# Two of sixteen heads laid out another way at the start, fewer row moves per pair, and two steps shifted

## The edit

The two tiles `low_high` and `high_low` become one, `split`, of four slots: low q, high k, high q, low k. What stood in different tiles is now adjacent, so three moves of parts a head do instead of four, and the mask rows of the keys go for both heads at once (24 rows by two heads): 12 moves a pair instead of 16. Semaphores are kept per head, and `scores` waits for head 0's at t == 0 and for head 1's at t == 1. The mask moves now stand ahead of the wait for the values. For head 0 of pair 0 no DMA is used: GpSimd, ScalarE and VectorE copy one block of 64 partitions each, then ScalarE and VectorE two pieces of mask rows each. Head 1 of pair 0 is moved by seven DMAs from SP. The two loads of k of pair 0 and those of the projection are issued from ScalarE. The reductions for the bits' offsets stand behind VectorE's copy. Both tails move: TensorE issues them in steps 8 and 10 and VectorE reads them in steps 9 and 11.

```diff
+        split = sb("split", [P, 4, S], fp32r, att)
+        HIGH, LOW = (2, 1), (0, 3)
...
+        def part_moves(par, h):
+            own = slice(D * h, D * h + D)
+            return [(dst.bitcast(fp32), src.bitcast(fp32)) for dst, src in
+                    ((lo_hi[par][0:D, :, h], split[own, 0:2]), (lo_hi[par][D:P, :, h], split[own, 2:4]),
+                     (hi_mask[par][0:D, :, h], split[own, 1:3]))]
+        def k_mask_moves(par, heads):
+            n = heads.stop - heads.start
+            return [(hi_mask[par][D:D + 4 * BITS, 0, heads, half * HALF:(half + 1) * HALF].bitcast(fp32),
+                     mask_rows[64 + 32 * half:64 + 32 * half + 4 * BITS, None, :].bitcast(fp32)
+                     .broadcast_to([4 * BITS, n, HALF])) for half in range(2)]
...
@@ sync
-            load_qk(0, 0)
-            for h in range(2):
-                sp.dma_start(proj_in[D * h:D * h + D, :].rearrange("p (n b) -> p n b", n=2),
-                             proj[:, None, :].broadcast_to([D, 2, BITS])).then_inc(s.const_d, 16)
+            load_q(0, 0)
             load_qk(1, 1)
...
                 sp.wait_ge(s.low_ready, i * UNITS + UNITS)
-                move_parts(par)
+                move_parts(par, 0)
+                move_parts(par, 1)
+                sp.wait_ge(s.masks_done, i + 1)
+                move_masks(par)
                 sp.wait_ge(s.v_loaded, i * 16)
                 sp.wait_ge(s.pv_done, i * 2 - 2)
                 load_v(i, par)
-                sp.wait_ge(s.masks_done, i + 1)
-                move_masks(par)
...
             sp.wait_ge(s.low_ready, UNITS)
-            move_parts(0, 4)
+            move_parts(0, 1)
             sp.wait_ge(s.rows_zeroed, 1)
             sp.wait_ge(s.masks_done, 1)
-            move_masks(0, 6)
+            for dst, src in k_mask_moves(0, slice(1, 2)) + q_mask_moves(0, 1):
+                sp.dma_start(dst, src).then_inc(s.first_masks, 16)
@@ gpsimd
-            gp.wait_ge(s.low_ready, UNITS)
-            for dst, src in part_moves(0)[4:]:
-                gp.dma_start(dst, src).then_inc(s.first_moved, 16)
-            gp.wait_ge(s.masks_done, 1)
-            for dst, src in mask_moves(0)[6:]:
-                gp.dma_start(dst, src).then_inc(s.first_moved, 16)
+            gp.wait_ge(s.high_ready, UNITS)
+            gp.wait_ge(s.low_ready, 2)
+            gp.tensor_copy(lo_hi[0][0:D, :, 0], split[0:D, 0:2].bitcast(fp32)).then_inc(s.first_h0, 1)
@@ scalar
+            for h in range(2):
+                act.dma_start(k_in[:, 0, :, h, :],
+                              k_pairs[:, h:h + 1, :].rearrange("p a (j d) -> p (a j) d", j=J)).then_inc(s.k_even, 16)
+            for h in range(2):
+                act.dma_start(proj_in[D * h:D * h + D, :].rearrange("p (n b) -> p n b", n=2),
+                              proj[:, None, :].broadcast_to([D, 2, BITS])).then_inc(s.proj_loaded, 16)
             for u in range(UNITS):
                 prep_high(0, u, first_ps[u])
+            act.wait_ge(s.high_ready, UNITS)
+            act.activation(hi_mask[0][0:D, :, 0], split[0:D, 1:3].bitcast(fp32), ACT.Copy).then_inc(s.first_h0, 1)
+            act.wait_ge(s.rows_zeroed, 1)
+            act.wait_ge(s.bits_sbuf, 1)
+            for half in range(2):
+                r = 64 + 32 * half
+                act.activation(hi_mask[0][D:D + 4 * BITS, 0, 0, half * HALF:(half + 1) * HALF],
+                               bits01[r:r + 4 * BITS, :], ACT.Copy, scale=BIG).then_inc(s.first_h0, 1)
@@ vector
-                    if prev and t == TILES - 1:
-                        tail(i - 1, 0)
-                    if prev2 and t == 0:
-                        tail(i - 2, 1)
+                    if prev and t in (TILES - 3, TILES - 1):
+                        tail(i - 1, t // (TILES - 1))
...
             for u in range(UNITS):
                 prep_low(0, u, first_ps[u])
+            ve.wait_ge(s.low_ready, UNITS)
+            ve.tensor_copy(lo_hi[0][D:P, :, 0], split[0:D, 2:4].bitcast(fp32)).then_inc(s.first_h0, 1)
+            bit_offsets()
             masks(0, warm=False)
+            ve.wait_ge(s.rows_zeroed, 1)
+            for half in range(2):
+                ve.tensor_copy(hi_mask[0][D:D + 2 * BITS, 1, 0, half * HALF:(half + 1) * HALF],
+                               bits01[32 * half:32 * half + 2 * BITS, :]).then_inc(s.first_h0, 1)
@@ tensor, scores(i, t, par, warm)
+                first = isinstance(i, int) and i == 0
+                if first and t == 0:
+                    pe.wait_ge(s.first_h0, FIRST)
+                elif t == 0:
+                    pe.wait_ge(s.parts_h0, i * PARTS)
+                    pe.wait_ge(s.masks_h0, i * MASKS0)
+                elif t == 1:
+                    pe.wait_ge(s.parts_h1, i * PARTS + PARTS)
+                    if first:
+                        pe.wait_ge(s.first_masks, 4 * 16)
+                    else:
+                        pe.wait_ge(s.masks_h1, i * MASKS1)
@@ tensor, pair
-                    if prev and t == TILES - 2:
+                    if prev and t == TILES - 4:
...
-                    if prev and t == TILES - 1:
+                    if prev and t == TILES - 2:
                         tail(i - 1, 1, [(s.tail_read, i * 2 - 1)])
```

149 lines of the change are left out of this document (78 added, 71 removed).

## The program it belongs to

```python
q_bits = (np.einsum('bhsd,dk->bhsk', q, proj) > 0)       # 6 bits; k_bits alike
mask = q_bucket[:, :, :, None] == k_bucket[:, :, None, :]
scores = np.where(mask, scale * np.matmul(q, k.transpose(0, 1, 3, 2)), -1000000000.0)
attn = np.exp(scores - scores.max(-1)) ; attn = attn / (attn.sum(-1) + 1e-09)
x = np.matmul(attn, v)                                   # 1536 tokens x 512
expert_idx = np.argmax(x @ w_gate, axis=1)               # first 384 tokens of an expert are kept
out[i] = gate_w[i] * (np.maximum(x[i] @ w1[e], 0) @ w2[e])
```

## Where the time went without the edit

| | us |
|---|---|
| median of three runs | 500.86 |
| the three runs | 498.24, 500.86, 501.91 |
| the profiled execution | 498.06 |
| its span | 496.3 |
| TensorE busy | 461.8 (93%) |
| VectorE busy | 334.3 (67%) |
| ScalarE busy | 262.0 (53%) |
| GpSimd busy | 40.7 (8%) |
| TensorE's share of the chain that ended last | 81% |
| SP's queue and DMA in that chain | 3% and 2% |

### Its profile

The page is one execution under the profiler, slowest core; times in us unless marked ns, Lnnn a source line. Parts: engine busy times, 40 slices in busy tenths (PEclk is TensorE's granted clock), DMA queues, the critical chain, the costliest instruction groups (busy, mean ns, idle before and its releaser), DMA issues.

```text
span 496.3 us, 8777 instructions
## 1 busy us (share of the span) xinstructions
PE 461.8 (93%) x2988; PEld 355.2 (72%) x2989; DVE 334.3 (67%) x699; ACT 262.0 (53%) x550; POOL 40.7 (8%) x58
## 2 busy tenths in 40 slices
PE   5488899999999999999999868999999999999994
PEld 2176657667667676676767437898989898989893
DVE  2077676877777777778787475857667676868540
ACT  2066656756657656665656234645555464737330
POOL 7100000000000000000031040000000001010101
PEclk9979999999999999999999979999999999999997
DMA  5949355695656959737616037566574839294300
GB/s 134 200 105 214 75 122 125 188 216 144 155 141 191 192 147 322 164 129 164 198 67 234 1 128 255 181 235 224 190 268 147 310 106 347 99 332 112 134 1 29
DMA packets 59212, 83.44 MB, mean 168 GB/s; under 512 B 29935, under 2 KB 32751, under 8 KB 59184
## 3 DMA queue, kind: packets, MB, share of 16 engines
q1 hardware_dynamic: 56624, 75.55, 52.7%
q0 software_dynamic: 2560, 7.52, 4.4%
HBM read 47.24 MB, written 16.81 MB: 129 GB/s over the span
## 4 chain that ended last, share of the span: by engine, by line
PE 81%; DVE 5%; ACT 4%; SPq 3%; DMA 2%; issue 2%; POOL 1%; ACTq 0%; POOLq 0%; DVEq 0%
PE score_ps L1028 18%; PE score_ps L1043 18%; PE pv_ps L906 13%; PE score_ps L878 12%; PE pT_ps L891 11%; ACT probs L466 3%; PE prep_ps L848 2%; PE prep_ps L838 2%; PE prep_ps L923 1%; PE pT_ps L1013 1%; PE prep_ps L924 1%; SPq L268 1%; DVE one_negmax L619 1%; SPq L264 1%; DMA slots<-dispatch 1%
## 5 line engine op out<-in xcount | busy, mean ns | idle before, releaser
L619 DVE TENSOR_REDUCE one_negmax<-score_ps 128x1 f32<-128x768 f32 x96 | 91.5, 953 | 30.8 <-PE score_ps L878 30.2
L466 ACT ACTIVATE probs<-score_ps,exp_coef 128x768 f32<-128x768 f32 x96 | 95.4, 993 | 8.0 <-DVE exp_coef L622 7.4
L478 ACT ACTIVATE probsT<-pT_ps 128x384 f32<-128x384 f32 x96 | 47.3, 493 | 84.8 <-PE pT_ps L891 84.3
L891 PEld LDWEIGHTS pT_ps<-ident,probs 128*128 128x128 f32 x576 | 64.7, 140 | 33.1 <-issue 16.2
L891 PE MATMUL pT_ps<-ident,probs 128*128 128x128 f32 x576 | 81.2, 277 | 3.2 <-DVE probsT L632 3.0
L906 PE MATMUL pv_ps<-probsT,v_in 128*64 128x384 f32 x384 | 72.5, 499 | 0.7 <-ACT xT_half L486 0.7
L632 DVE COPY probsT<-pT_ps 128x384 f32<-128x384 f32 x96 | 53.3, 555 | 25.5 <-PE pT_ps L891 25.5
L878 PE MATMUL score_ps<-hi_mask 128*128 128x384 f32 x192 | 58.7, 387 | 11.9 <-DMA hi_mask<-mask_rows 7.3
L545 ACT ACTIVATE w_hi<-w_raw 128x512 fp32r<-128x512 f32 x64 | 40.0, 624 | 35.1 <-PE score_ps L1043 35.1
L1043 PE MATMUL score_ps<-w_hi,h_hi 128*128 128x512 f32 x128 | 51.0, 399 | 0.0
L1043 PE MATMUL score_ps<-w_hi,h_lo 128*128 128x512 f32 x128 | 50.5, 395 | 0.0
(11 more groups left out here) (131 smaller groups left out, 606.3 us busy)
## 6 DMA issues: line engine op xcount, KB each, us to landing
w_raw<-in_moe_w SPq DMA_DIRECT2D x16, 2048.0 KB, 8.5
dispatch<-zero_row SPq DMA_DIRECT2D x6, 1028.0 KB, 5.5
lo_hi<-low_high SPq DMA_DIRECT2D x15, 384.0 KB, 5.0
lo_hi<-high_low SPq DMA_DIRECT2D x15, 384.0 KB, 6.1
slots<-dispatch SPq DMA_DIRECT2D x8, 514.0 KB, 3.8
q_in<-in_q SPq DMA_DIRECT2D x32, 96.0 KB, 2.6
k_in<-in_k SPq DMA_DIRECT2D x16, 192.0 KB, 3.2
v_in<-in_v SPq DMA_DIRECT2D x8, 384.0 KB, 3.9
```

The lines of the kernel that those rows point to most:

```text
L466: act.activation(probs[:, t % NP, :].rearrange("p (a c) -> p a c", a=2), score_ps[t % 2][:, :, 0:HALF], ACT.Exp, bias=exp_coef[:, t, 1:2], ...
L478: act.activation(probsT[:, j // JH, h, JH:J, (j % JH) * P:(j % JH + 1) * P], pT_ps[1][:, 0:HALF].rearrange("p (a c) -> p a c", a=JH), ACT. ...
L619: ve.tensor_reduce(one_negmax[:, t, 1:2], score_ps[t % 2][:, :, 0:HALF], AX.XY, ALU.max, negate=True).then_inc(s.max_done, 1)
L891: last = pe.transpose(pT_ps[bank_n][:, a * P:(a + 1) * P], probs[:, t % NP, kt * P:(kt + 1) * P], ident[:])
```

## Timing with the edit

The kernel now needs 2.7% less time.

| | before | after |
|---|---|---|
| median | 500.52 us (4 runs, 498.24 to 501.91) | 487.31 us (4 runs, 486.59 to 488.94) |
| ratio of after to before | | 0.9731, 95% interval 0.9704 to 0.9758 |
| profiled execution | 498.06 us, span 496.3 | 487.02 us, span 485.3 |
| mean granted clock | 0.981 | 0.989 |

The forecast was 487.9 us. The medians differ by 13.2 us, the two profiled spans by 11.0, and the second number is the one that can be followed through a trace. So the forecast for the profiled execution, 485.1 us, was 1.9 us too low, while the one for the median held. "Span" is the time from the first to the last instruction of the profiled execution.

The account below looks back on a forecast made before the run. Bound: the start, idle engines awaiting mask moves from 20 to 25.6 us; in the loop TensorE is busy 31.28 of 31.67 us. Head 0 8.0, clock 0.9, border 1.5, tails 2.6: 500.9 - 13.0 = 487.9 us, range 484 to 492.5.

Parts of the forecast that it names:

- Loads of pair 0: At the start: q and k land sooner, so the transposes start up to 0.76 us earlier, when two warm-up matmuls end.
- Head 0 by engines: Pair 0's start: engine copies replace moves, operands ready at about 14.2 us, first scores 8.0 us earlier.
- The figure 17.7: Forecast start in us of the first scores, right behind TensorE's seven warm-up matmuls, instead of 25.7.
- Head 1 by DMA: Pair 0, step 1: masks land at 18.9 us, before the scores want them at 19.2; no cost, at worst 2.3 us.
- rival (a): Pair 0: head 1 lands late, possibly through VectorE and GpSimd excluding each other; costs up to 2.3 us; chance 0.18.
- The clock: After the first scores: they start at full granted clock, so the third maximum follows in 4.5 us; gain 0.9, bounds 0 and 1.9.
- Border of pairs 0 and 1: TensorE's wait there, read as one for pair 1's masks, goes: 1.5 us, or 0 if masks stay late.
- the two reasons that I gave: Border of pairs 0 and 1: four issues fewer, and masks no longer behind the wait for the values; together 1.5 us.
- Tails: Pair loop: moved tails remove step 9's wait and speed up scores, 0.45 us a pair over six pairs, 2.6 us.
- The sum: Whole kernel: 8.0 + 0.9 + 1.5 + 2.6 = 13.0 us saved; profiled execution 485.1 us, median 487.9.
- (b): Pair loop: the moved tails give nothing, as some other wait fills the place; 490.5 us; chance 0.10.
- upper ends of clock and tails: Largest gains allowed: 1.9 us from the full clock after the first scores, 3.1 us from the tails over seven pairs.

Follow-up runs that it names:

- both_heads_engines: Changed kernel with pair 0's head 1 also laid out by engine copies, two mask moves on SyncE, 2 warm-up matmuls in place of 7: 485.12 us, ratio 0.9677.
- early_reductions: Kernel with both heads by engine copies and split tails, with VectorE's five reductions put ahead of its two projection copies: 482.33 us, ratio 0.9637.
- tails_back: Changed kernel with both tails back in the steps where they stood before the change: 490.42 us, ratio 0.9771.
- masks_late: Changed kernel with each pair's mask moves again issued behind the load of the values and its waits: 487.21 us in a single run.
- head0_sp_dma: Changed kernel without the engine copies for head 0 of pair 0, all fourteen moves issued by SyncE: 498.22 us, ratio 0.9933.
- head0_pool_dma: Changed kernel without the engine copies, head 0's seven moves issued by GpSimd and head 1's left on SyncE: 495.98 us, ratio 0.9919.

## Looking back

### Why the prediction was right, and where it was not

**Loads of pair 0, 0.76 us: wrong.** It was 0.18. The step that failed is that the loads land by 6.65 us because the DMA engines had room. The room was used, as the window of 2.5 to 5 us shows (share 1.16 and 236 GB/s, against 0.72 and 162), but a load of q took 3.7 us to land (median) instead of 3.0. The Trainium skill's rule that I weighed and set aside (DMA: Bandwidth & Descriptors, Issuing engines are not separate DMA queues) was nearer: two issuers share the engines. Holding pair 1's loads back brought no more than 0.21 us; what the earlier loads of the projection cost is open.

**Head 0 by engines, 8.0 us: right, and measured by undoing it (7.9).** Its own terms: ScalarE's and GpSimd's copies were forecast at 2.0 and at most 3.5 us and took 1.48 and 1.46; the operands stood at 14.4, forecast 14.2. The figure 17.7 is right by luck, as two errors cancel. The low parts ended 0.58 us late (10.43, not 9.85), and TensorE's warm-up held it 5.71 us (12.01 to 17.72), where I took the group's 6.28, the last matmul's modelled end included.

**Head 1 by DMA, no cost: wrong in size, inside its bound.** It waited 0.77 us: rival (a), at a third of its price. I let the masks land near the middle of 17.1 to 21.5 us; the last landed at about 20. The part moves ahead of them are what fills the queue: without them (both_heads_engines) step 1 starts 2.78 us earlier. VectorE added to it: bits came at 12.56 where with the same hash they come at 12.13 (early_reductions). The five reductions (0.6 us) stood between the copy and the bits, and the copy had taken 1.45 beside GpSimd's. A copy of the same size, head 1's, took 0.96 beside an idle GpSimd. So the exclusion in rival (a) is real but small here: GpSimd's cast was over at 11.10, not 12.9, and delayed VectorE by 0.5 us, not 3.0.

**The clock, 0.9 us: mechanism right, size under.** Until the hash of pair 1 the shift is 8.58: 8.00 from the first scores, less 0.77 for head 1, so the pace gave 1.35, inside 0 to 1.9. The third maximum began 4.87 us after the first scores (22.59), so 4.10 without head 1's wait, where I forecast 4.5.

**Border of pairs 0 and 1, 1.5 us: right,** 1.54, and it was not the tails' doing, as tails_back keeps it. Of the two reasons that I gave, one plays no part: with the masks behind the values again (masks_late) nothing changes.

**Tails, 2.6 us: too much.** They gave 1.4. Step 9's wait went and step 0's scores took 0.70, as forecast. The step that failed is that moving tail 1 out of step 11 costs nothing ("0.81 back"). I did not ask what it had hidden there: the exponential that step 1's scores now stand behind, 0.89 - 0.70 = 0.19 us a pair. 0.45 - 0.19 is 0.26, and 0.27 is what a pair in the loop gained (31.67 to 31.40, not to 31.2). It came in five intervals between marks, and only 0.08 behind the last mark, where I counted six pairs.

**The sum.** 8.58 + 1.54 + 1.40 = 11.5 us in place of 13.0. The profiled spans differ by 11.0, as 0.95 us are lost in the scatters in the profile of the changed kernel and 0.4 gained behind them. The medians differ by 13.2, so the median was forecast well by luck, for a reason that is not in the sum: the profiled execution of before lies 2.5 us below its median, that of after 0.3. In the traces three places differ from profile to profile: the transposes and hash (up to 2.8 us), the last scatters (up to 1.0 us) and the first expert (18.47, 18.90 or 20.44 us). Before's profile has short forms of all three. That its other executions had the long forms fits their times, but no trace of them was taken: this stays argued.

**Slips in the working.** 6 x 0.45 is 2.7, not 2.6. The upper ends of clock and tails beside the rest come to 14.5, not 14.2, and 13.0 less the prices of (a) and (b) is 8.1, not 8.4: the range should have been 0.3 us wider at each end. None of them bears on the mechanism.

### What to carry to other kernels

Where a first tile waits for layout moves, count their bytes at the rate that the trace shows and their time from issue to landing before anything else; three idle engines had head 0's rows laid out 11 us before the moves did here (14.4 against 25.6 us), and where TensorE still had 3.3 us of warm-up ahead of it, only 8 of the 11 could be had. When a piece of work is moved to cover one wait, look up which wait it covered where it stood, and split it if both need cover: that was worth 2.4 us more here at the last row numbers. And compare profiles stage by stage at marks in the program, since single executions can differ outside the stage that an edit touches by more than the edit is worth.

### What the runs showed of the hardware

- VectorE instructions with one operand, from SBUF to SBUF, were held while GpSimd ran a memset or a cast: two copies of 64 x 12 took 0.35 us alone and 1.48 beside a memset; a multiply of 128 x 384 took 0.42 and 1.52; a cast of 64 x 1536 took 0.96 and 1.45 (the quick one stays in its partitions, the slow one moves across 64). GpSimd is held too: its second cast of 64 x 1536 in both_heads_engines, begun while VectorE's ran, took 2.08 us instead of 1.46. The low parts (one operand from PSUM, 0.55 us each) and the five reductions took the same time beside GpSimd's work.
- TensorE ran near half pace over the transposes (1.54 us instead of 0.87) and the hash (2.79 instead of 1.50) in two of the profiles, and over the first transposes in some others, with the granted clock shown as 1.00.
- Three moves of 384 KB from SBUF to SBUF on one queue took 4.4 to 6.4 us each from issue to landing, at 188 to 198 GB/s in all. SyncE took 1.77 us to issue two small mask moves with no part moves ahead of them, and 3.43 behind three. Four took it from 2.98 us (the last moves in head0_sp_dma) to 7.60 (head0_pool_dma, with two queues at work).
